# Solutions that cross halves, counts ahead of ranks, and two late pieces on POOL: one change to a delta-rule and expert kernel

## The chip, the cores and the metric

The kernel runs on one core of one Trainium2 chip. The metric is device time in microseconds. "Before" is the kernel without the change, "after" the one with it.

## The reference, cut to what matters

```python
# delta rule: batch 4, 8 heads, 768 steps, head dimension 48
k_n = k / (np.linalg.norm(k, axis=-1, keepdims=True) + 1e-06)
for t in range(S):
    y[:, :, t] = einsum('bhd,bhde->bhe', q[:, :, t], state)
    v_old = einsum('bhde,bhd->bhe', state, k_n[:, :, t])
    state += beta[:, :, t] * einsum('bhd,bhe->bhde', k_n[:, :, t], v[:, :, t] - v_old)
x = y.transpose(0, 2, 1, 3).reshape(3072, 384)
# dense layer: 384 -> 2048 -> 384
x = (np.maximum(x @ w_in, 0) ** 2) @ w_out
# one of 8 experts per token: 384 -> 1024 -> 384
logits = x @ w_gate
expert = argmax(logits, axis=1); gate = softmax(logits)[expert]
out[expert == e] = gate * (np.maximum(x @ w1[e], 0) @ w2[e])
```

## The kernel before, in words

The 768 steps are cut into 12 chunks of 64, two of which make a pair (`t` from 0 to 5; `par` tells the two apart). The 32 heads form 16 pairs of heads; of each, one head lies in rows 0 to 63 and one in rows 64 to 127, and the second eight pairs of heads (`g` = 1) lie the other way round. For a chunk the kernel forms the products of keys, inverts a triangular block matrix (VectorE, with small matmuls between), and then goes through a few stages of 32 small matmuls each on TensorE: `keys_on_state`, `solve` (the inverse TT times the right sides R, giving U), `update_state` (keys times U), `scores`, and the outputs. Each float32 matmul shows in the trace as two pieces. A matmul takes 64 rows of the array (where its inputs lie) and 64 columns (where its outputs land): a quadrant.

All of this is laid into the dense layer, whose blocks run all the time: six tiles of 512 tokens, 16 blocks each, and per block `up` (nine matmuls), relu and two squares on ScalarE, `block_lo` (h_l) on VectorE, `down` (nine matmuls). The dense layer of a tile follows its pair of chunks by one. The order is written out by hand: `lagging` cuts the loop over blocks into 32 slots a tile, two a block, and `delta_slot` of each engine says what it does in each slot. `front` holds TensorE's, VectorE's, ScalarE's, POOL's and SyncE's parts.

For the norms of the keys ScalarE squares them, VectorE sums the squares (`sum_squares`, slot 25), ScalarE takes the root (`roots`, slot 28) and VectorE makes the factors (`norms`, slot 29), one pair ahead.

After its dense layer a tile of tokens is routed: `gate_logits`, `choose` (the expert of each token), `ranks` (matmuls that count, for each token, those before it with the same expert: RK, and those of the whole tile: ADD), `count` and `places` on VectorE, `mark_spots` (here_x). After the last tile, `slots` makes the list by which tokens are gathered for the expert layer. Beside the last tile ScalarE and POOL split the first two experts' weights into a high and a low part (`expert_hi`, `expert_lo`, 16 pieces each).

A solve is written as follows, its outputs on the same rows as its inputs:

```python
for g in range(2):
    for i in range(8):
        for half in range(2):
            r, p = half_of(half ^ g), 8 * g + i
            last = pe.matmul(P[g][r, D * i:D * (i + 1)], TT[r, NP * par + p, :], R[r, p, :], ...)
    last.then_inc(sv_done, 1)
```

Of the kernel before, what the change touches and what calls it, by code (L numbers as in the profile page):

```python
# [8 lines left out]
ALU = mybir.AluOpType  # L9
# [30 lines left out]
FIRST = 8  # L40
LAG = 12
GROUPS = ((8, 10), (10, 18), (18, 26), (26, NSLOT))
NRING = 6
# [10 lines left out]
def delta_tiles(nc):  # L54


    with ExitStack() as space:
        def sb(name, shape):
            return space.enter_context(nc.sbuf_tensor(name, shape, F32))

        return dict(
            kT=[sb(f"kT{p}", [128, NP, C]) for p in range(2)], qT=sb("qT", [128, NP, C]),
            kk=[sb(f"kk{p}", [128, 2, NP, HC]) for p in range(2)],
            vv=sb("vv", [128, 2 * NP, D]), sq=sb("sq", [128, 2 * NP, D]), beta=sb("beta", [128, NCH, 2 * NP]),
            Lm=sb("Lm", [128, 2 * NP, HC]), MT=sb("MT", [128, NP, HC]), TT=sb("TT", [128, 2 * NP, HC]),
            blocks=[sb(n, [128, 2 * NP, BLK]) for n in ("blk", "Xt", "Xn")], C1=sb("C1", [128, NP, BLK]), XT=sb("XT", [128, (BLK + 1) * BLK]),
            prod=sb("prod", [128, BLK * BLK // 4]), R=sb("R", [128, NP, D]), U=sb("U", [128, NP, HC]),
            St=[sb(f"St{p}", [128, NP, HC]) for p in range(2)], y3=sb("y3", [128, TILE]),
            stril=[sb(f"stril{p}", [128, HC]) for p in range(2)], triu=[sb(f"triu{p}", [128, HC]) for p in range(2)],
            small=sb("small", [128, 10, 2 * NP]))  # L70

# [43 lines left out]
def front(nc, ctx, block, banks, routed, delta, dense, late, experts, kT_in, qT_in, k_in, v_in, beta_in, w_raw, w_gate, w1, w2, w_scratch, x1_scratch,  # L115
# [11 lines left out]
    def sem(name):  # L127
# [25 lines left out]
    full_l, full_u = x_raw[:, 0, 0:C], x_raw[:, 0, C:2 * C]  # L153
    ss, root, guard, rn, rn2, ng = (small[:, n, :] for n in range(6))
    norm, ngT = [small[:, 6 + p, :] for p in range(2)], [small[:, 8 + p, :] for p in range(2)]

# [11 lines left out]
        "acc_done", "x1T_done", "x1_done", "x1_out", "lgT_done", "lgT_copied", "lg_done"))  # L168
    r_consts, r_step, sh_done, exp_done, picked_done, ranked, gate_done, placed = (sem(x) for x in (
        "r_consts", "r_step", "sh_done", "exp_done", "picked_done", "ranked", "gate_done", "placed"))  # L170
    here_done, parts_done, listed, turn_done = (sem(x) for x in ("here_done", "parts_done", "listed", "turn_done"))
# [4 lines left out]
    consts, zeros, from_state, root_ready = sem("consts"), sem("zeros"), sem("from_state"), sem("root_ready")  # L176
    swapped = sem("swapped")
    sq_done, ss_done, root_done, norm_step, ng_done, nv_done = (sem(x) for x in (
# [16 lines left out]
    ADD = AUX[:, B * NE:B * NE + NE]  # L195
    LIST = ACC[0][:, 0:NS]
    LASTC = 2 * NCH - 1

# [28 lines left out]
    def block_cols(n):  # L227
        return slice(BLK * (n % 2), BLK * (n % 2 + 1))

    def pairs(g):  # L230
# [132 lines left out]
    def _(pool):  # L363
# [46 lines left out]
    def _(act):  # L410
# [64 lines left out]
        def copy_U(c, g):  # L475
            act.wait_ge(sv_done, 2 * c + g + 1)
            after(act, y_done, c)
            act.activation(U[:, pairs(g), 0:D], per_pair(P[g], D), ACT.Copy).then_inc(u_done, 1)

# [61 lines left out]
        def delta_slot(t, s):  # L541
# [109 lines left out]
    def _(dve):  # L651
        NST = 8

        def sum_squares(t):
            dve.wait_ge(sq_done, t + 1)
            after(dve, root_done, t)
            dve.tensor_reduce(ss, sq[:, :, :], AX.X, ALU.add).then_inc(ss_done, 1)

# [137 lines left out]
        def new_state(c, g):  # L796
            dve.wait_ge(su_done, c + 1)
            after(dve, y_done, c)
            after(dve, s_new, 2 * (c - 1) + g + 1)
            dve.tensor_tensor(St[(c + 1) % 2][:, pairs(g), 0:D], St[c % 2][:, pairs(g), 0:D], per_pair(P[g], D),  # L800
                              ALU.add).then_inc(s_new, 1)

        def mask_scores(c, g, banks=P):
            dve.wait_ge(m_done, c + 1)
            after(dve, y_done, c)
            dve.tensor_tensor(MT[:, pairs(g), :], per_pair(banks[g], HC), triu[c % 2][:, :].unsqueeze(1).broadcast_to([128, 8, HC]),
                              ALU.mult).then_inc(mt_done, 1)

# [53 lines left out]
        def count(t):  # L862
            dve.wait_ge(ranked, t + 1)
            then(dve.tensor_tensor(filled[(t + 1) % 2][:, :], filled[t % 2][:, :], ADD, ALU.add))

        def places(t):

            if t < NCH - 1:
# [3 lines left out]
            over = steps[:, 1:NCOL].unsqueeze(1).broadcast_to([128, B, NCOL - 1])  # L872
            then(dve.tensor_tensor(rank[:, :, :], RK.rearrange("p (b e) -> p b e", b=B),
                                   over_columns(filled[t % 2][:, :]), ALU.add))
# [60 lines left out]
        def delta_slot(t, s):  # L935
# [154 lines left out]
    def _(pe):  # L1090
# [16 lines left out]
        def scores(t, par, banks=P):  # L1107
# [9 lines left out]
            for i in range(8):  # L1117
                for g in range(2):
                    for half in range(2):
                        r, p = rows_of(half), 8 * g + i  # L1120
                        last = pe.matmul(banks[g][half_of(half ^ g), HC * i:HC * (i + 1)], kT[t % 2][r, p, cols],
                                         qT[r, p, cols], start=True, stop=True)
# [18 lines left out]
        def solve(t, par):  # L1141
# [44 lines left out]
        def outputs_of_chunk(t, par, banks=P):  # L1186
# [3 lines left out]
            pe.wait_ge(mt_done, 2 * c + 2)  # L1190
            for g in range(2):
                if g == 1:
                    pe.wait_ge(from_state, c + 1)
                for b, q in product(range(2), (0, 2, 1, 3)):
                    x, cols = q // 2, slice(HC * (4 * g + 2 * b + q % 2), HC * (4 * g + 2 * b + q % 2 + 1))
                    for half in range(2):
                        r, p = half_of(half ^ g), 8 * g + 4 * b + q
                        last = pe.matmul(banks[x][half_of(half ^ x), cols], U[r, p, :], MT[r, p, :], start=c == 0,  # L1198
                                         stop=c == 0 or g == b == q % 2 == 1)
                last.then_inc(y_done if g == 1 else from_state, 1)  # L1200

# [113 lines left out]
        def ranks(t):  # L1315
# [490 lines left out]
```

## Time and profile before

| | us |
|---|---|
| three runs | 931.85, 933.91, 935.74 (median 933.91) |
| the profiled execution | 935.84 |
| its span, first to last instruction | 934.1 |
| mean granted clock of TensorE | 0.981 of full speed |
| TensorE busy | 886.0 (95%) |
| VectorE, ScalarE, POOL busy | 466.5, 411.8, 194.2 |

The table says which engine has the least room. The rows further down come from four views: the chain of waits (what released each step of the work that ended last), the timeline (instructions in order, with the idle time ahead of each and what ended it), the totals, and the list of DMA issues.

### The profile page before, as it was taken

Reading aid. Unit: us, or ns where it says so; the run is one execution under the profiler, and the core shown is the slowest. Engines: PE = TensorE matmul, PEld = TensorE weight load, DVE = VectorE, ACT = ScalarE, POOL = GpSimd, SP = SyncE. Lnnn points to the kernel's source line nnn. Section 1 sums busy time; section 2 is a strip of 40 time slices with the busy share of each in tenths; the row PEclk is TensorE's granted clock in tenths of the full one; section 3 lists DMA queues with packets and bytes.
Section 4 is the critical chain, followed back from the end, with each engine's and each line's share of the span. In section 5 each row is a group of like instructions: output and inputs, shape, how many; then the busy total and the mean of one; then the engine's idle time right before and its main releaser. Section 6 shows DMA issues by size and latency. Waiting matters only on the chain.

```text
span 934.1 us, 27223 instructions
## 1 busy us (share of the span) xinstructions
PE 886.0 (95%) x10977; PEld 750.3 (80%) x10978; DVE 466.5 (50%) x970; ACT 411.8 (44%) x745; POOL 194.2 (21%) x146
## 2 busy tenths in 40 slices
PE   4578999999999999999999999979999999999998
PEld 4577778788878887878788887768989898898987
DVE  8999678745874587446732253352224232232221
ACT  4135754754465446543643465613332333333232
POOL 3000000000000000000000032517667460575211
PEclk9679999999999999989999999999999999999999
DMA  8009856653755366535553777318677452552100
GB/s 334 4 4 329 319 198 227 260 189 136 241 192 195 130 227 218 199 106 167 182 181 110 241 279 289 107 58 289 211 253 295 152 202 76 195 212 83 61 24 6
DMA packets 33153, 167.70 MB, mean 180 GB/s; under 512 B 4862, under 2 KB 8100, under 8 KB 27170
## 3 DMA queue, kind: packets, MB, share of 16 engines
q1 hardware_dynamic: 26402, 136.51, 41.1%
q0 software_dynamic: 6560, 29.70, 8.9%
q8 instruction: 75, 1.23, 0.5%
q14 instruction: 20, 0.16, 0.1%
q10 hardware_dynamic: 96, 0.10, 0.0%
HBM read 143.08 MB, written 23.40 MB: 178 GB/s over the span
## 4 chain that ended last, share of the span: by engine, by line
PE 85%; DVE 7%; issue 3%; ACT 2%; DMA 2%; POOL 1%; ACTq 0%; DVEq 0%; POOLq 0%
PE ACC L1292 7%; PE HP L1279 7%; PE ACC L1293 7%; PE ACC L1294 7%; PE HP L1281 6%; PE HP L1280 6%; PE HP L1669 5%; PE ACC L1700 4%; PE ACC L1701 4%; PE ACC L1702 4%; PE HP L1671 4%; PE HP L1670 4%; PE P L1156 3%; PE P L1680 3%; PE P L1198 1%
## 5 line engine op out<-in xcount | busy, mean ns | idle before, releaser
L401 POOL TENSOR_TENSOR we_l<-raw_e,we_h 128x768 fp32r<-128x768 f32 x16 | 29.7, 1872 | 567.8 <-ACT we_h L539 567.8
L505 ACT ACTIVATE relu<-HP 128x512 f32<-128x512 f32 x96 | 57.4, 598 | 196.7 <-PE HP L1281 196.7
L819 DVE TENSOR_TENSOR h_l<-h,h_h 128x512 fp32r<-128x512 f32 x96 | 66.4, 692 | 131.3 <-ACT h_h L513 131.0
L1292 PE MATMUL ACC<-h_h,ring 128*128 128x512 f32 x288 | 117.8, 409 | 2.8 <-DVE h_l L819 2.8
L1279 PE MATMUL HP<-x_h,ring 128*128 128x512 f32 x288 | 117.9, 410 | 1.6 <-DVE x_l L812 1.6
L1293 PE MATMUL ACC<-h_h,ring 128*128 128x512 f32 x288 | 113.3, 393 | 0.0
L1294 PE MATMUL ACC<-h_l,ring 128*128 128x512 f32 x288 | 113.0, 392 | 0.0
L1281 PE MATMUL HP<-x_l,ring 128*128 128x512 f32 x288 | 112.6, 391 | 0.0
L1280 PE MATMUL HP<-x_h,ring 128*128 128x512 f32 x288 | 112.6, 391 | 0.0
L1511 POOL TENSOR_TENSOR we_l<-raw_e,we_h 128x1536 fp32r<-128x1536 f32 (+2 forms) x24 | 84.1, 3524 | 20.3 <-DMA we_h<-in_w 19.9
L1613 DVE TENSOR_TENSOR hT_l<-P,hT_h 128x512 fp32r<-128x512 f32 x60 | 38.7, 686 | 93.6 <-ACT hT_h L1562 93.6
L1700 PE MATMUL ACC<-we_h,hT_h 128*128 x240 | 83.4, 347 | 0.0
L1701 PE MATMUL ACC<-we_l,hT_h 128*128 x240 | 80.9, 337 | 0.0
L1702 PE MATMUL ACC<-we_h,hT_l 128*128 x240 | 80.8, 337 | 0.0
L1669 PE MATMUL HP<-we_h,xT_h 128*128 x186 | 76.3, 410 | 3.6 <-DVE xT_l L1606 3.0
L1555 ACT ACTIVATE h_slot<-HP 128x512 f32<-128x512 f32 x62 | 37.0, 597 | 94.8 <-PE HP L1671 93.9
L1606 DVE TENSOR_TENSOR xT_l<-ACC,xT_h 128x384 fp32r<-128x384 f32 x31 | 17.3, 557 | 116.8 <-ACT xT_h L1549 116.8
L1671 PE MATMUL HP<-we_h,xT_l 128*128 x186 | 73.6, 396 | 0.0
L1670 PE MATMUL HP<-we_l,xT_h 128*128 x186 | 73.6, 396 | 0.0
L1292 PEld LDWEIGHTS ACC<-h_h,ring 128*128 128x128 f32 x288 | 54.4, 189 | 16.4 <-DVE h_l L819 3.7
L1279 PEld LDWEIGHTS HP<-x_h,ring 128*128 128x128 f32 x288 | 54.1, 188 | 16.6 <-issue 4.8
L1294 PEld LDWEIGHTS ACC<-h_l,ring 128*128 128x128 f32 x288 | 54.5, 189 | 11.9
(229 smaller groups left out, 1665.0 us busy)
## 6 DMA issues: line engine op xcount, KB each, us to landing
ring<-w_scratch SPq DMA_DIRECT2D x80, 768.0 KB, 4.5
raw_e<-in_w SPq DMA_DIRECT2D x16, 1536.0 KB, 6.6
w_scratch<-ring SPq DMA_DIRECT2D x16, 768.0 KB, 4.7
we_h<-in_w POOLq DMA_DIRECT2D x6, 1536.0 KB, 9.3
kT<-in_kT SPq DMA_DIRECT2D x6, 1024.0 KB, 7.8
kk<-in_k SPq DMA_DIRECT2D x6, 1024.0 KB, 6.8
qT<-in_qT SPq DMA_DIRECT2D x6, 1024.0 KB, 6.9
we_h<-in_w POOLq DMA_DIRECT2D x6, 1024.0 KB, 6.2
```

What stands on the lines that cost most here:

```text
L1279: pe.matmul(HP[n % 2][:, :], win_h[:, cols], x_h[:, k, :], start=k == 0, stop=False)
L1280: pe.matmul(HP[n % 2][:, :], win_l[:, cols], x_h[:, k, :], start=False, stop=False)
L1281: last = pe.matmul(HP[n % 2][:, :], win_h[:, cols], x_l[:, k, :], start=False, stop=k == KD - 1)
L1292: pe.matmul(ACC[m][:, :], wout_h[:, cols], h_h[n % 2][:, :], start=f == 0, stop=False)
L1293: pe.matmul(ACC[m][:, :], wout_l[:, cols], h_h[n % 2][:, :], start=False, stop=False)
L1294: last = pe.matmul(ACC[m][:, :], wout_h[:, cols], h_l[n % 2][:, :], start=False, stop=f == NF1 - 1)
L1669: pe.matmul(HP[n][:, :], xT_h[:, lhs], wh[:, cols], start=k == 0, stop=False)
L1670: pe.matmul(HP[n][:, :], xT_h[:, lhs], wl[:, cols], start=False, stop=False)
L1671: last = pe.matmul(HP[n][:, :], xT_l[:, lhs], wh[:, cols], start=False, stop=k == KD - 1)
L1700: pe.matmul(bank[:, 0:DM], h_hi, wh[:, cols], start=f == 0, stop=False)
L1701: pe.matmul(bank[:, 0:DM], h_hi, wl[:, cols], start=False, stop=False)
L1702: last = pe.matmul(bank[:, 0:DM], h_lo, wh[:, cols], start=False, stop=f == NF2 - 1)
```

## The change

**Solves.** From pair 3 on, the pairs of heads 4 to 7 of each eight write their solution to the other half of the rows and the other PSUM bank, and the solve takes the pairs in the order 0, 4, 1, 5, and so on. U then holds these heads in crossed halves; the keys for the state update are put in that layout on the host, and scores, masks, U's copies, state sums and outputs follow. Since the squares are taken from those keys, half of the sums of squares lie in the wrong half: two small DMAs on ScalarE's queue swap them, and the root waits for them. Roots and norms move by one slot. A solve signals once, at its end.

**Routing.** ADD is formed ahead of RK; for the last tile RK goes to a bank of its own, and `count` waits for ADD alone.

**POOL.** Before the last two of its 16 pieces POOL waits until five groups of here_x are marked.

```diff
+CROSS = 3
...
+    def crossing(t, p):
+        return p // 4 % 2 if t >= CROSS else 0
+    def home(t, p):
+        g, i = p // 8, p % 8
+        return (g ^ i // 4, 4 * g + i % 4) if t >= CROSS else (g, i)
...
         def expert_lo(i):
             pool.wait_ge(cast_done, i + 1)
+            if i == 2 * WE // PART - 2:
+                pool.wait_ge(here_done, NCH - 1)
...
         def roots(t):
             act.wait_ge(ss_done, t + 1)
+            after(act, ss_in, 32 * (t - CROSS + 1))
+        def cross_sums(t):
+            act.wait_ge(ss_done, t + 1)
+            for half in range(2):
+                act.dma_start(by_crossing(ss)[half_of(half), :, 1, :],
+                              ss_far[half_of(1 - half), :].rearrange("p (c q) -> p c q", q=4)).then_inc(ss_in, 16)
...
-            elif s == 28 and t + 2 < NCH:
+            elif s == 26 and t + 2 < NCH:
+                cross_sums(t + 2)
+            elif s == 29 and t + 2 < NCH:
                 roots(t + 2)
...
         def sum_squares(t):
-            dve.tensor_reduce(ss, sq[:, :, :], AX.X, ALU.add).then_inc(ss_done, 1)
+            if t < CROSS:
+                dve.tensor_reduce(ss, sq[:, :, :], AX.X, ALU.add).then_inc(ss_done, 1)
+            else:
+                after(dve, ss_in, 32 * (t - CROSS))
+                sides = sq[:, :, :].rearrange("p (c x q) d -> p c x q d", x=2, q=4)
+                dve.tensor_reduce(by_crossing(ss)[:, :, 0, :], sides[:, :, 0], AX.X, ALU.add)
+                dve.tensor_reduce(ss_far.rearrange("p (c q) -> p c q", q=4), sides[:, :, 1], AX.X,
+                                  ALU.add).then_inc(ss_done, 1)
...
         def count(t):
-            dve.wait_ge(ranked, t + 1)
+            dve.wait_ge(counted if t == NCH - 1 else ranked, t + 1)
...
-            elif s == 29 and t + 2 < NCH:
+            elif s == 30 and t + 2 < NCH:
                 norms(t + 2)
...
             for g in range(2):
-                for i in range(8):
+                for i in (0, 4, 1, 5, 2, 6, 3, 7):
                     for half in range(2):
                         r, p = half_of(half ^ g), 8 * g + i
-                        last = pe.matmul(P[g][r, D * i:D * (i + 1)], TT[r, NP * par + p, :], R[r, p, :],
-                                         start=True, stop=True)
-                last.then_inc(sv_done, 1)
+                        far = crossing(t, p)
+                        bank, col = (far, 4 * g + i % 4) if t >= CROSS else (g, i)
+                        last = pe.matmul(P[bank][half_of(half ^ g ^ far), D * col:D * (col + 1)], TT[r, NP * par + p, :],
+                                         R[r, p, :], start=True, stop=True)
+                if t < CROSS:
+                    last.then_inc(sv_done, 1)
+            if t >= CROSS:
+                last.then_inc(sv_done, 2)
...
         def update_state(t, par):
-                        r, p = half_of(half ^ g), 8 * g + i
-                        last = pe.matmul(P[g][half_of(half), D * i:D * (i + 1)], kk[t % 2][r, par, p, :], U[r, p, 0:D],
+                        p = 8 * g + i
+                        x, col = home(t, p)
+                        r = half_of(half ^ x)
+                        last = pe.matmul(P[x][half_of(half), D * col:D * (col + 1)], kk[t % 2][r, par, p, :], U[r, p, 0:D],
...
         def ranks(t):
-            pe.matmul(RK, upper[:, :], cols, start=True, stop=False)
+            for b in range(B):
+                last = pe.matmul(ADD, ones[:, :], cols[:, NE * b:NE * (b + 1)], start=b == 0, stop=b == B - 1)
+            last.then_inc(counted, 1)
+            order = RK if t < NCH - 1 else LAST_RK
+            pe.matmul(order, upper[:, :], cols, start=True, stop=False)
             for b in range(1, B):
-                pe.matmul(RK[:, NE * b:], ones[:, :], cols[:, 0:NE * (B - b)], start=False, stop=False)
-            for b in range(B):
-                last = pe.matmul(ADD, ones[:, :], cols[:, NE * b:NE * (b + 1)], start=False, stop=b == B - 1)
+                last = pe.matmul(order[:, NE * b:], ones[:, :], cols[:, 0:NE * (B - b)], start=False, stop=b == B - 1)
```

The scores use `home` as the state update does; `copy_U`, `new_state`, `mask_scores` and the outputs address the same layout in two blocks of four pairs.

How instructions move on their engines is seen in three places. TensorE, the first solve of pair 3, behind the up of a block; P0 and P1 are the two PSUM banks. Before:

```order
L1280 MATMUL HP1<-x_h,ring 128x512
L1281 MATMUL HP1<-x_l,ring 128x512
L1156 MATMUL P0<-R,TT 64x48 [waits l_done,r_done,tt_diag]
L1156 MATMUL P0<-R,TT 64x48 x15
L1156 MATMUL P1<-R,TT 64x48 x16
L1292 MATMUL ACC0<-h_h0,ring 128x512 [waits hl_done]
```

Now the first rows of the solve, which go on in this way to 32:

```order
L1343 MATMUL HP1<-x_h,ring 128x512
L1344 MATMUL HP1<-x_l,ring 128x512
L1213 MATMUL P0<-R,TT 64x48 [waits l_done,r_done,tt_diag]
L1213 MATMUL P0<-R,TT 64x48
L1213 MATMUL P1<-R,TT 64x48 x2
L1213 MATMUL P0<-R,TT 64x48 x2
L1213 MATMUL P1<-R,TT 64x48 x2
L1213 MATMUL P0<-R,TT 64x48 x2
```

The banks alternate in twos, where sixteen matmuls in a row went to one bank. ScalarE, the second half of the slots of pair 3, where the norms of pair 4 are made (small is the tile that holds sums and roots, TT<-P is copy_N). Before:

```order
L513 ACTIVATE h_h<-relu 128x512 [waits down_done]
L471 ACTIVATE TT<-P 32x16x32 [waits n_done]
L471 ACTIVATE TT<-P 32x16x32 x3
L505 ACTIVATE relu<-HP 128x512 [waits hh_done,up_done]
L511 ACTIVATE h<-relu 128x512 [waits hl_done,relu_done]
L513 ACTIVATE h_h<-relu 128x512 [waits down_done]
L428 ACT_TABLE_LOAD [waits ng_done]
L428 ACTIVATE small<-small 128x32 [waits ss_done]
```

Now:

```order
L549 ACTIVATE h_h<-relu 128x512 [waits down_done]
L459 DMA small<-small 64x4x4 [waits ss_done]
L459 DMA small<-small 64x4x4
L503 ACTIVATE TT<-P 32x16x32 [waits n_done]
L503 ACTIVATE TT<-P 32x16x32 x3
L541 ACTIVATE relu<-HP 128x512 [waits hh_done,up_done]
L547 ACTIVATE h<-relu 128x512 [waits hl_done,relu_done]
L549 ACTIVATE h_h<-relu 128x512 [waits down_done]
L453 ACT_TABLE_LOAD [waits ng_done,ss_in]
L453 ACTIVATE small<-small 128x32 [waits ss_done]
```

Two DMAs stand between the squares of a block and copy_N, and the table load ahead of the root waits for them (ss_in); the root keeps its place among the blocks. TensorE, the last tile's ranks (P<-ident and HP<-ident turn its outputs). Before:

```order
L1333 MATMUL P<-ident,x1T 128x128 [waits relu_done]
L1333 MATMUL P<-ident,x1T 128x128 x5
L1321 MATMUL AUX<-picked,upper 128x32 [waits picked_done]
L1323 MATMUL AUX<-picked,ones_sq 128x24
L1323 MATMUL AUX<-picked,ones_sq 128x16
L1323 MATMUL AUX<-picked,ones_sq 128x8
L1325 MATMUL AUX<-picked,ones_sq 128x8 x4
L1333 MATMUL HP<-ident,x1T 128x128 x6
```

Now:

```order
L1398 MATMUL P<-ident,x1T 128x128 x5
L1385 MATMUL AUX<-picked,ones_sq 128x8 [waits picked_done]
L1385 MATMUL AUX<-picked,ones_sq 128x8 x3
L1388 MATMUL ACC<-picked,upper 128x32
L1390 MATMUL ACC<-picked,ones_sq 128x24
L1390 MATMUL ACC<-picked,ones_sq 128x16
L1390 MATMUL ACC<-picked,ones_sq 128x8
L1398 MATMUL HP<-ident,x1T 128x128 x6
```

The four matmuls of the counts come first, and the ranks go to another bank.

## Rows read from the trace of the kernel before

**Rows 1.** The page's first part: busy us (share of the span) xinstructions per engine.

```profile
PE 886.0 (95%) x10977; PEld 750.3 (80%) x10978; DVE 466.5 (50%) x970; ACT 411.8 (44%) x745; POOL 194.2 (21%) x146
```

**Rows 2.** The chain that ended last, 296 to 330: start us, us, what.

```profile
297.01 2.00 PE P L1156 x64
...
304.97 1.08 PE P L1172 x64
...
312.00 1.08 PE P L1136 x64
```

**Rows 3.** Timeline of TensorE, 404 to 420: start, us, engine, line, what [idle before].

```profile
414.80 3.44 PE L1156 MATMUL P<-R,TT 64*64 64x48 f32 x60 [1.85 <-issue]
```

**Rows 4.** Timeline of ScalarE, 268 to 286 and 295 to 304 (last row).

```profile
276.71 0.62 ACT L513 ACTIVATE h_h<-relu 128x512 fp32r<-128x512 f32 x1
...
281.24 0.60 ACT L505 ACTIVATE relu<-HP 128x512 f32<-128x512 f32 x1 [1.63 <-PE HP L1281]
...
283.04 1.28 ACT L428 ACT_TABLE_LOAD   x1
...
285.32 0.60 ACT L505 ACTIVATE relu<-HP 128x512 f32<-128x512 f32 x1 [0.76 <-PE HP L1281]
...
298.74 0.85 ACT L478 ACTIVATE U<-P 128x384 f32<-128x384 f32 x2
```

**Rows 5.** Timeline of VectorE, 268 to 286 and 284 to 296.

```profile
277.36 0.69 DVE L819 TENSOR_TENSOR h_l<-h,h_h 128x512 fp32r<-128x512 f32 x1 [0.45 <-ACT h_h L513]
...
287.42 0.69 DVE L819 TENSOR_TENSOR h_l<-h,h_h 128x512 fp32r<-128x512 f32 x1 [0.22 <-PE ACC L1294]
```

**Rows 6.** Timeline of VectorE, 558.8 to 563 and 578 to 632.

```profile
559.02 0.19 DVE L846 TENSOR_TENSOR shifted<-AUX,top 128x32 f32<-128x32 f32 x1
559.25 1.53 DVE L848 TENSOR_SCALAR equal<-shifted 128x32 f32<-128x32 f32 x1
...
603.13 4.21 DVE L888 TENSOR_SCALAR here_x<-spots,spot,token 128x128 fp32r<-128x128 f32 x4
607.26 0.68 DVE L819 TENSOR_TENSOR h_l<-h,h_h 128x512 fp32r<-128x512 f32 x1
607.86 1.10 DVE L888 TENSOR_SCALAR here_x<-spots,spot,token 128x128 fp32r<-128x128 f32 x4
...
612.69 0.18 DVE L848 TENSOR_SCALAR equal<-shifted 128x32 f32<-128x32 f32 x1
...
614.69 0.16 DVE L864 TENSOR_TENSOR filled<-filled,AUX 128x8 f32<-128x8 f32 x1 [0.44 <-PE AUX L1325]
```

**Rows 7.** Timeline of ScalarE and its DMA issues (ACTq), 66 to 74.

```profile
68.94 2.13 ACTq L252 DMA_DIRECT2D x_raw<-y  x3
```

**Rows 8.** Timeline of TensorE, 283 to 293.

```profile
291.32 0.50 PE L1292 MATMUL ACC<-h_h,ring 128*128 128x512 f32 x1
```

**Rows 9.** DMA: queues (packets, MB, share), issues (KB, median us to landing).

```profile
q10 hardware_dynamic: 96, 0.10, 0.0%
...
x1T<-in_w_raw SPq DMA_DIRECT2D x8, 384.0 KB, 8.7
...
x_raw<-y ACTq DMA_DIRECT2D x3, 32.0 KB, 2.2
```

**Rows 10.** Timeline of POOL, 549 to 565 and 578 to 632.

```profile
558.90 3.65 POOL L401 TENSOR_TENSOR we_l<-raw_e,we_h 128x768 fp32r<-128x768 f32 x2 [0.56 <-ACT we_h L539]
...
603.08 3.66 POOL L401 TENSOR_TENSOR we_l<-raw_e,we_h 128x768 fp32r<-128x768 f32 x2 [0.43 <-ACT we_h L539]
```

**Rows 11.** Timeline of ScalarE, 578 to 632.

```profile
605.73 0.61 ACT L513 ACTIVATE h_h<-relu 128x512 fp32r<-128x512 f32 x1
```

**Rows 12.** Timeline of TensorE, 600 to 632.

```profile
607.99 0.50 PE L1292 MATMUL ACC<-h_h,ring 128*128 128x512 f32 x1 [1.42 <-DVE h_l L819]
...
613.60 0.28 PE L1321 MATMUL AUX<-picked,upper 128*128 128x32 f32 x1
...
614.07 0.59 PE L1325 MATMUL AUX<-picked,ones_sq 128*128 128x8 f32 x4
```

More of the change, by code:

```diff
@@ L69, in delta_tiles @@
             stril=[sb(f"stril{p}", [128, HC]) for p in range(2)], triu=[sb(f"triu{p}", [128, HC]) for p in range(2)],
-            small=sb("small", [128, 10, 2 * NP]))
+            small=sb("small", [128, 11, 2 * NP]))
 def dense_tiles(nc):
@@ L154, in front @@
     ss, root, guard, rn, rn2, ng = (small[:, n, :] for n in range(6))
+    ss_far = small[:, 10, 0:NP]
     norm, ngT = [small[:, 6 + p, :] for p in range(2)], [small[:, 8 + p, :] for p in range(2)]
@@ L168, in front @@
         "acc_done", "x1T_done", "x1_done", "x1_out", "lgT_done", "lgT_copied", "lg_done"))
-    r_consts, r_step, sh_done, exp_done, picked_done, ranked, gate_done, placed = (sem(x) for x in (
-        "r_consts", "r_step", "sh_done", "exp_done", "picked_done", "ranked", "gate_done", "placed"))
+    r_consts, r_step, sh_done, exp_done, picked_done, ranked, counted, gate_done, placed = (sem(x) for x in (
+        "r_consts", "r_step", "sh_done", "exp_done", "picked_done", "ranked", "counted", "gate_done", "placed"))
     here_done, parts_done, listed, turn_done = (sem(x) for x in ("here_done", "parts_done", "listed", "turn_done"))
@@ L176, in front @@
     consts, zeros, from_state, root_ready = sem("consts"), sem("zeros"), sem("from_state"), sem("root_ready")
-    swapped = sem("swapped")
+    swapped, ss_in = sem("swapped"), sem("ss_in")
     sq_done, ss_done, root_done, norm_step, ng_done, nv_done = (sem(x) for x in (
@@ L196, in front @@
     LIST = ACC[0][:, 0:NS]
+    LAST_RK = ACC[1][:, 0:B * NE]
     LASTC = 2 * NCH - 1
@@ L228, in block_cols, with by_crossing, homed, by_four @@
         return slice(BLK * (n % 2), BLK * (n % 2 + 1))
+    def crossing(t, p):
+        return p // 4 % 2 if t >= CROSS else 0
+    def by_crossing(sums):
+        return sums.rearrange("p (c x q) -> p c x q", x=2, q=4)
+    def home(t, p):
+        g, i = p // 8, p % 8
+        return (g ^ i // 4, 4 * g + i % 4) if t >= CROSS else (g, i)
+    def homed(tile, x):
+        return tile.rearrange("p (n q) d -> p n q d", q=4)[:, slice(1, 3) if x else slice(0, 4, 3)]
+    def by_four(bank, width):
+        return bank[:, 0:8 * width].rearrange("p (n q d) -> p n q d", n=2, q=4)
     def pairs(g):
@@ L477, in copy_U @@
             after(act, y_done, c)
-            act.activation(U[:, pairs(g), 0:D], per_pair(P[g], D), ACT.Copy).then_inc(u_done, 1)
+            if c < 2 * CROSS:
+                act.activation(U[:, pairs(g), 0:D], per_pair(P[g], D), ACT.Copy).then_inc(u_done, 1)
+            else:
+                act.activation(U[:, :, 0:D].rearrange("p (g x q) d -> p x g q d", x=2, q=4)[:, g], by_four(P[g], D),
+                               ACT.Copy).then_inc(u_done, 1)
         def copy_y(t, par, x, banks=P):
@@ L799, in new_state @@
             after(dve, s_new, 2 * (c - 1) + g + 1)
-            dve.tensor_tensor(St[(c + 1) % 2][:, pairs(g), 0:D], St[c % 2][:, pairs(g), 0:D], per_pair(P[g], D),
-                              ALU.add).then_inc(s_new, 1)
+            new, old = (St[n % 2][:, :, 0:D] for n in (c + 1, c))
+            if c < 2 * CROSS:
+                dve.tensor_tensor(new[:, pairs(g), :], old[:, pairs(g), :], per_pair(P[g], D), ALU.add).then_inc(s_new, 1)
+            else:
+                dve.tensor_tensor(homed(new, g), homed(old, g), by_four(P[g], D), ALU.add).then_inc(s_new, 1)
         def mask_scores(c, g, banks=P):
@@ L805, in mask_scores @@
             after(dve, y_done, c)
-            dve.tensor_tensor(MT[:, pairs(g), :], per_pair(banks[g], HC), triu[c % 2][:, :].unsqueeze(1).broadcast_to([128, 8, HC]),
-                              ALU.mult).then_inc(mt_done, 1)
+            mask = triu[c % 2][:, :].unsqueeze(1)
+            if c < 2 * CROSS:
+                dve.tensor_tensor(MT[:, pairs(g), :], per_pair(banks[g], HC), mask.broadcast_to([128, 8, HC]),
+                                  ALU.mult).then_inc(mt_done, 1)
+            else:
+                dve.tensor_tensor(homed(MT[:, :, :], g), by_four(banks[g], HC),
+                                  mask.unsqueeze(1).broadcast_to([128, 2, 4, HC]), ALU.mult).then_inc(mt_done, 1)
         def rows_lo(t):
@@ L872, in places @@
             over = steps[:, 1:NCOL].unsqueeze(1).broadcast_to([128, B, NCOL - 1])
-            then(dve.tensor_tensor(rank[:, :, :], RK.rearrange("p (b e) -> p b e", b=B),
+            dve.wait_ge(ranked, t + 1)
+            then(dve.tensor_tensor(rank[:, :, :], (RK if t < NCH - 1 else LAST_RK).rearrange("p (b e) -> p b e", b=B),
                                    over_columns(filled[t % 2][:, :]), ALU.add))
@@ L1120, in scores @@
                         r, p = rows_of(half), 8 * g + i
-                        last = pe.matmul(banks[g][half_of(half ^ g), HC * i:HC * (i + 1)], kT[t % 2][r, p, cols],
+                        x, col = home(t, p)
+                        last = pe.matmul(banks[x][half_of(half ^ x), HC * col:HC * (col + 1)], kT[t % 2][r, p, cols],
                                          qT[r, p, cols], start=True, stop=True)
@@ L1190, in outputs_of_chunk @@
             pe.wait_ge(mt_done, 2 * c + 2)
-            for g in range(2):
-                if g == 1:
+            for near in range(2):
+                if near == 1:
                     pe.wait_ge(from_state, c + 1)
-                for b, q in product(range(2), (0, 2, 1, 3)):
+                for n, q in product(range(2), (0, 2, 1, 3)):
+                    g, b = (near ^ n, n) if t >= CROSS else (near, n)
                     x, cols = q // 2, slice(HC * (4 * g + 2 * b + q % 2), HC * (4 * g + 2 * b + q % 2 + 1))
                     for half in range(2):
-                        r, p = half_of(half ^ g), 8 * g + 4 * b + q
+                        r, p = half_of(half ^ near), 8 * g + 4 * b + q
                         last = pe.matmul(banks[x][half_of(half ^ x), cols], U[r, p, :], MT[r, p, :], start=c == 0,
-                                         stop=c == 0 or g == b == q % 2 == 1)
-                last.then_inc(y_done if g == 1 else from_state, 1)
+                                         stop=c == 0 or near == n == q % 2 == 1)
+                last.then_inc(y_done if near == 1 else from_state, 1)
         def outputs(t, par):
@@ L1774, in exchanged, with by_position @@
         return np.concatenate([a[:NP // 2], a[NP // 2:, ::-1]])
-    def by_position(a, width):
+    def by_position(a, width, cross=NCH):
         out = np.zeros((NCH, 2, HC, 2, NP, width), np.float32)
         out[..., :D] = exchanged(a.reshape(NP, 2, NCH, 2, HC, D)).transpose(2, 1, 4, 3, 0, 5)
+        for p in range(NP):
+            if p // 4 % 2:
+                out[cross:, :, :, :, p] = out[cross:, ::-1, :, :, p].copy()
         return out
```

4 lines of the change are left out of this document (3 added, 1 removed).

## The prediction

> **What bounds the kernel now.** I read the totals first. TensorE is busy for 886.0 us, 95% of the span, VectorE for 50% and ScalarE for 44% [rows 1]. So what counts is TensorE's own work, and the few places where it stands still. I then looked along the chain of waits for small matmuls that are dearer than their like. Three lines of the recurrence issue 64 pieces with 48 columns at a time: solve (L1156), update_state (L1172), keys_on_state (L1136). A solve takes 2.00 us of the chain, an update 1.08 and keys on state 1.08 [rows 2]. That is 31 ns from piece to piece against 17. By the code, a solve's matmuls use two quadrants of the array (each half of the rows to the same half of the outputs) and one PSUM bank for sixteen matmuls in a row; those of the other two lines pass over four quadrants and both banks in turn. Each solve stands on the chain whole: the next dense matmul starts when it ends.
>
> One solve, the second of pair 4, is odd: after four pieces TensorE waits 1.85 us for nothing that the profile shows, and the other 60 pieces take 3.44 us [rows 3]. At the pace of the other solves 60 pieces take 1.88, so 1.85 + 3.44 - 1.88 = 3.4 us are lost there, at least. Nothing in the change addresses it.
>
> The last place is the end of the dense layer, where POOL, VectorE and TensorE meet; see the tail below.
>
> **The solves.** Pairs of chunks 3, 4 and 5 hold six solves, 32 matmuls (64 pieces) each. The change adds and removes none; it alternates banks in twos and sends half of them to the other half of the outputs. Their order of quadrants and banks is then that of keys_on_state, with the shape of update_state. So I take 1.09 us, the 1.08 rounded up, for 2.00: 0.91 saved six times, **-5.46 us**. Bounds: nothing (2.00 stays) and 0.92 each.
>
> The first half of a solve no longer signals alone, so ScalarE's first copy of U must wait for the whole solve. In pair 3 the solve starts at 297.01 and would end by 298.1; ScalarE reaches that copy at 298.74, behind its relu and squares [rows 4]. It costs nothing as long as those take longer than the solve.
>
> Scores and update_state keep their 32 matmuls, but their order of banks and quadrants turns over once in the middle, where four pieces follow on quadrants just used. At worst these go at 31 ns instead of 17: 0.056 us, 11 times (six scores, five updates), 0.6 us; at best nothing. Each still has a free neighbour, so I take a third, **+0.2**. The copies of U, the masks and the state sums move as many elements as before, half of them in two blocks per row; their engines are not on the chain there, so zero.
>
> **The swapped sums.** For pairs 3 to 5 the keys lie crossed, so half of the sums of squares must change halves. VectorE reduces in two instructions instead of one; behind them come scale_values and a block's h_l, which waited 0.45 us for ScalarE anyway [rows 5], and a short instruction of VectorE takes some 0.2 us [rows 6]. So zero. ScalarE gains two DMA issues ahead of copy_N. Its only three such issues took 2.13 us together, 0.71 each [rows 7]; two are 1.42, and the relu behind copy_N had 1.63 us of idle time ahead of it [rows 4]. Zero again, with 0.2 to spare.
>
> Then ScalarE's square root waits for the landing. The sums can leave at about 277.4 (when the square that starts at 276.71 is done), the table load ahead of the root started at 283.04, and the next relu had 0.76 us to spare [rows 4]. So a landing of up to 5.7 us delays nothing. VectorE's norms and a block's h_l follow the root; that h_l is ready at 288.11, and TensorE comes to its matmuls at 291.32 [rows 5, 8]. These 3.2 us more make it 8.9 until TensorE waits. The nearest landings are 2.2 us (ScalarE's own queue, 32 KB) and 8.7 us (384 KB behind other loads in the opening) [rows 9]. The first is nearest: same queue, between places of SBUF, little data. Zero, and zero at 8.7 too. Moving the roots from slot 28 to 29 and the norms from 29 to 30 passes no other instruction of their engines.
>
> **The tail.** VectorE's fourth here_x group takes 4.21 us from 603.13, the fifth 1.10 [rows 6], and POOL's last two pieces run from 603.08 to 606.74 [rows 10]. That VectorE waits for POOL is seen earlier too: equal takes 1.53 us beside a POOL piece and 0.18 without one, while the difference from PSUM (shifted) takes 0.19 beside one [rows 6, 10]. So the last h_l starts at 607.26, although ScalarE gave its input at 605.73 + 0.61 = 606.34 [rows 11], and TensorE waits 1.42 us, until 607.99 [rows 12]. With the two pieces held back until the fifth group is marked, the fourth takes 1.1 us, h_l starts at 606.37, and the down starts 0.89 earlier: **-0.89 us**. What is late next is ScalarE's chain of relu and squares, which keeps the rest of TensorE's wait. Behind POOL's new wait only the gathers are queued, and they wait for the routing anyway.
>
> The two pieces then run from about 608.15 to 611.8. VectorE's copy, maximum and difference from PSUM don't mind; its first operation that would, equal, comes at 612.69 - 0.89 = 611.80 [rows 6]. That is a tie: if POOL is slower, it costs up to some 0.3 us. I take zero.
>
> Counts ahead of ranks: TensorE's eight small matmuls start at 613.60, and the four for the counts are the last, from 614.07 [rows 12]; VectorE starts filled at 614.69, after 0.44 us of waiting for them [rows 6], so it was free at 614.25. With the counts first, four matmuls end by about 614.2, and VectorE starts at 614.28: **-0.41**, between nothing and 0.44. From there VectorE's chain runs to the slot lists, and the expert layer moves up with it. In the five earlier tiles the new order saves nothing, since VectorE still waits for all eight.
>
> **Sum.** -5.46 + 0.2 - 0.89 - 0.41 = -6.56. The profiled execution took 935.84 us (934.1 of span and 1.7 around it) and would take 929.3. It stands 1.93 us above the median of the three runs, 933.91; from that median I get **927.3 us**, 0.7% less. What a measurement of this kernel can tell from no change is about 0.5%, 4.7 us: the line lies at 929.2.
>
> **Rivals.** (a) *Half the pace.* The two matmuls of a pair still write one bank one after the other, and perhaps only every second step overlaps. Then a solve takes 1.55, the six give 2.7, and the time is 933.9 - 2.7 + 0.2 - 1.3 = 930.1. Against it: keys_on_state has that very order, and goes at 17 ns [rows 2].
> The Trainium skill, page "TensorEngine Tiling (Array Packing)", section "Instruction Overhead", speaks for this side: it gives a matmul an overhead of some 60 cycles, so that one column takes as long as sixty. By that page 64 pieces could not take under some 1.6 us (an estimate, 25 ns each at 2.4 GHz), the six solves would give 2.4 us, and the kernel would take some 930.4. The trace disagrees for lines of this shape: 1.08 us for 64 pieces.
>
> (b) *The solve stays at 2.00 us*, because something in TT or R, not quadrants and banks, sets its pace: only the tail is left, 932.6 us. Nothing in the profile shows such a cause, and update_state's tiles have the same shapes.
>
> (c) *One more stall* like that of [rows 3], since instructions are now used up faster in six places: 927.3 + 3.4 = 930.7. For it: it struck in a solve. Against it: the lines that already go at 17 ns show none. The reverse, that the stall of now is missing, gives 923.9.
>
> (d) *The sums land late*, and the change loses. Each of the two DMAs moves 256 runs of 16 bytes, where the three of 2.2 us moved 32 packets each (96 on that queue in all [rows 9]). If landing grew with that number, it would take 2.2 x 8 = 17.6 us, 8.7 past the 8.9 that are covered, in three places: +26, some 953 us. It decides from 8.9 us on. Against it: 384 KB land in 8.7 us even in the crowded opening [rows 9].
>
> **Chances.** Forecast 0.78, (a) 0.08, (b) 0.05, (c) 0.05, (d) 0.04. The range reaches from 923.9, the forecast without the stall, to 931.5, which takes in (a), (c) and the worst of the small terms (+0.4 at the turns, +0.3 at equal, +0.4 without the counts); (b), (d) and some scatter are left out. Of the forecast 0.72 lies under 929.2 and 0.06 above it; with (a) to (c) no change gets 0.24, and slower is (d), 0.04.
>
> **What would show it.** Six solves of 1.1 us on the chain and the other six at 2.0; keys, scores and updates still at 1.1; no idle time of ScalarE ahead of the three square roots on the new DMAs; the here_x group near 603 at 1.1 us and TensorE's wait behind it halved; filled some 0.03 us behind the reciprocal. A solve above 1.3 us, or a relu of the dense layer late behind a root, makes the prediction wrong.

## The result and the profile after

The kernel with the change took **929.25 us** (median of 20 runs, 925.77 to 932.23), the kernel before, run beside it on the same chip, 936.16 (20 runs, 931.1 to 942.66). The ratio is 0.9921, with a 95% interval of 0.9902 to 0.9940: faster by 0.8%. The forecast was 927.3 us from a base of 933.91, a gain of 6.6 us; the two medians lie 6.9 apart, and the interval reaches from 5.6 to 9.2. Two later sets gave 928.85 (12 runs, ratio 0.9923 [0.9890, 0.9957]) and 928.38 (6 runs, 0.9894 [0.9846, 0.9941]), some 7 and 10 us less by their ratios.

The profiled execution took 927.17 us, with a span of 925.4 where it was 934.1. The first part of its page:

```profile
PE 879.9 (95%) x10977; PEld 744.6 (80%) x10978; DVE 464.6 (50%) x973; ACT 412.5 (45%) x745; POOL 194.4 (21%) x146
```

TensorE has the same 10977 instructions as in [rows 1] and is busy for 6.1 us less. The solve's group in the totals by line (out<-in, pieces | busy us, mean ns | idle ahead of it) stood at 28.1 us before:

```profile
L1213 PE MATMUL P<-R,TT 64*64 64x48 f32 x768 | 21.5, 227 | 4.9 <-ACT TT L503 2.9 <-issue 1.8
```

So the solves alone lost 6.6 us. The chain that ended last, with the lines of [rows 2] among it (start, us, what):

```profile
226.48 2.00 PE P L1213 x64
...
295.30 1.08 PE P L1213 x64
...
302.34 1.08 PE P L1234 x64
...
309.37 1.08 PE P L1191 x64
...
317.77 1.08 PE P L1213 x64
...
385.65 1.08 PE P L1213 x64
...
410.28 1.14 PE P L1213 x57
...
479.66 1.08 PE P L1213 x64
...
500.77 0.71 PE P L1213 x36
501.59 0.67 PE P L1213 x25
```

The last solve of pair 2 still takes 2.00. Of the six solves of pairs 3 to 5 four take 1.08, as update_state (L1234) and keys_on_state (L1191) do, and those did not get dearer. The second solve of pair 4 takes 1.14 behind a standstill, and the last solve comes in two parts and takes 1.49 until the next matmul starts.

To see where the rest went, I compared the starts of all TensorE matmuls, which are the same in number and order in both traces. The table is worked out from them: the time between two matmuls after, less the time between the same two before.

| place (us of the kernel before) | after less before, us |
|---|---|
| two solves of pair 3 | -0.92, -0.92 |
| first solve of pair 4 | -0.93 |
| second solve of pair 4, with its standstill | -2.31 |
| two solves of pair 5 | -0.92, -0.51 |
| all stretches between these solves, apart from the two standstills | 0.00 to -0.07 each |
| wait ahead of the last down, 606 to 608 | -0.86 |
| counts, 617 to 622 | -0.43 |
| standstills of TensorE: near 267 gone, near 460 new | -1.1, +0.96 |
| landing of the first gathered rows, 622 to 632 | +0.59 |
| a wait for POOL at 812 gone | -0.62 |
| the opening and the pairs 0 to 2 | -0.66 |

The six solves come to -6.5, tail and counts to -1.3, the last four rows to -0.8. Three of these four differ from run to run: experiment 1, whose solves don't cross, stands still at that place near 460 too (1.62 us); a third profile of the change waits 0.80 us for POOL near 805; and in the opening the kernels of before and of experiment 1, alike up to there, lie 0.9 us apart. For the landing it is open (last section).

### The profile page after: what moved, and what is told of

Its sections match the earlier page's. It is cut to its first block, busy times and chain, and to the rows that moved or that the text cites. A ratio compares the mean times of both kernels' runs of the same rounds, so it can differ in the third digit from the quotient of the medians.

```text
span 925.4 us, 27238 instructions
## 1 busy us (share of the span) xinstructions
PE 879.9 (95%) x10977; PEld 744.6 (80%) x10978; DVE 464.6 (50%) x973; ACT 412.5 (45%) x745; POOL 194.4 (21%) x146
## 3 DMA queue, kind: packets, MB, share of 16 engines
q8 instruction: 75, 1.23, 0.5%
q10 hardware_dynamic: 1728, 0.12, 0.1%
## 4 chain that ended last, share of the span: by engine, by line
PE 86%; DVE 8%; issue 3%; ACT 1%; DMA 1%; ACTq 0%; POOL 0%; DVEq 0%; POOLq 0%
PE ACC L1355 7%; PE HP L1342 7%; PE HP L1344 7%; PE HP L1343 7%; PE ACC L1356 7%; PE ACC L1357 7%; PE HP L1734 5%; PE HP L1736 5%; PE HP L1735 5%; PE ACC L1765 5%; PE ACC L1766 5%; PE ACC L1767 5%; PE P L1745 3%; PE P L1213 2%; PE P L1261 1%
## 5 line engine op out<-in xcount | busy, mean ns | idle before, releaser
L1636 ACT ACTIVATE rows<-ACC 128x384 f32 (+1 forms) x31 | 15.2, 491 | 110.4 <-PE ACC L1767 110.4
```

## The experiments

Where no count of runs is given, a time is that of a single execution; otherwise it is a median. Single times of the change spread over 6.5 us and those of the kernel before over more, so a single time settles nothing here, and these experiments are read from their traces. Shifts inside a kernel are worked out as in the table, against the profile after.

**1. Banks without quadrants.** The kernel before, in which only the order of banks changes: from pair 3 on, two matmuls to one bank, two to the other; every solution stays in its own half.

```diff
-for g in range(2):
-    for i in range(8):
+for g, i in product(range(2), range(8)) if t < 3 else [(g, i) for i in range(8) for g in range(2)]:
```

> The kernel before, but from pair 3 on the solves take their matmuls so that the two PSUM banks alternate in twos; every matmul keeps its own half of the outputs, so only two quadrants are used, and one signal is sent at the end. Quadrant theory (what counts is that four quadrants take turns): the six solves stay at 2.0 us. Bank theory (what counts is that two matmuls in a row go to another bank): 1.1 us. Rival: both are needed in part, some 1.5 us. With bank theory the time is that of before less some 5 us; the tail is as before.

It took 937.59 us beside a single 942.25 of the kernel before; that gap is within the spread. Its chain, from pair 3 on:

```profile
296.21 2.00 PE P L1155 x64
```

The other solves of pairs 3 to 5 take 2.00 to 2.12 too, but for the one with the standstill. Alternating banks alone gives a solve nothing; it needs the quadrants.

**2. Quadrants in longer runs.** The kernel with the change, but the pairs of heads of a solve in plain order: sixteen pieces in a row at the same two quadrants, not four.

```diff
-                for i in (0, 4, 1, 5, 2, 6, 3, 7):
+                for i in range(8):
```

> The kernel after, but a solve takes its pairs of heads in plain order, so that eight matmuls in a row stay in one bank and on two quadrants before they cross. Theory (the turns count, not the crossing as such): the six solves fall back to 1.9 to 2.0 us, all else as after: some 5 us over after. Rival (the crossing is enough, since the array looks further ahead): 1.1 us.

931.91 us. The chain:

```profile
296.20 1.44 PE P L1213 x64
```

1.44 us, neither 2.0 nor 1.1: both theories missed. With only three changes of quadrants, 0.56 of the 0.92 us is already there. So the pace is not set from one matmul to the next alone. A run between the two was to show how it depends on the length:

```diff
-                for i in (0, 4, 1, 5, 2, 6, 3, 7):
+                for i in (0, 1, 4, 5, 2, 3, 6, 7):
```

> The kernel with the change, but the solve takes the pairs of heads in the order 0, 1, 4, 5, 2, 3, 6, 7: four matmuls (eight pieces) in a row at the same two quadrants, where the change has two and the plain order, measured at 1.44 us a solve, has eight. Theory (a few pieces of work wait their turn ahead of each quadrant, so each change of quadrants saves a fixed time: three changes saved 0.56 us of 2.00, 0.19 each): seven changes save up to 1.3, more than there is to save, so 1.1 us a solve. Rival (a solve's time goes with the share of matmuls that follow on their own quadrants: 2.00 with no change, 1.44 with three, 1.08 with fifteen): about 1.25 us, on the line between 1.44 and 1.08.

932.51 us in its one execution. The chain:

```profile
296.94 1.12 PE P L1213 x63
```

1.12 us with seven changes of quadrants: the proportional theory (1.25) falls, and the theory of a fixed saving per change gave the time, 1.1. That the saving per change is fixed is not shown: three changes saved 0.56 us, seven 0.88 and fifteen 0.92, so it only shows that few changes bring nearly all. That work waits its turn ahead of each quadrant, so that two quadrants still work off theirs while the next two are fed, would explain it; the runs show the durations, not the queue. Whether four quadrants would also do within one bank was not tried: in all these orders the bank changes together with the quadrants.

**3. POOL as before.** The change without POOL's new wait.

```diff
-            if i == 2 * WE // PART - 2:
-                pool.wait_ge(here_done, NCH - 1)
```

> The kernel after without POOL's wait ahead of its last two pieces. Theory: the fourth here_x group takes some 4.2 us again instead of 1.1, TensorE waits 1.4 us for the last h_l instead of 0.6, and the routing comes 0.9 us later relative to the last up. Rival (the here_x groups were slow for another reason): the group stays at 1.1 us.

930.28 us. VectorE's timeline (start, us, engine, line, what, [idle before]):

```profile
597.84 4.20 DVE L940 TENSOR_SCALAR here_x<-spots,spot,token 128x128 fp32r<-128x128 f32 x4
601.96 0.68 DVE L870 TENSOR_TENSOR h_l<-h,h_h 128x512 fp32r<-128x512 f32 x1
602.56 1.11 DVE L940 TENSOR_SCALAR here_x<-spots,spot,token 128x128 fp32r<-128x128 f32 x4
```

That is [rows 6] again, and the down behind it comes 0.89 us later. The 0.89 reaches the end of the routing whole: from the last h_l to the list of tokens (ids) VectorE needs 16.03 us with the wait and 16.02 without. Behind it, in this pair of profiles, 0.6 of the 0.89 is lost again, since the gathered rows land in 3.61 us here and in 4.21 with the change; the last section comes back to that.

**4. Counts behind the ranks.** The change with the counts' matmuls last again, and `count` waiting for all eight.

```diff
-            dve.wait_ge(counted if t == NCH - 1 else ranked, t + 1)
+            dve.wait_ge(ranked, t + 1)
```

> The kernel after with the counts behind the ranks again and waited for with them, the ranks of the last tile still in their own bank. Theory: filled starts some 0.4 us behind the reciprocal instead of right behind it, and the lists come 0.4 us later. Rival (VectorE's chain behind it has slack): filled is later but the slot list is not.

929.58 us. The same wait as in [rows 6] is back, and with it 0.44 us; from filled to the list of tokens VectorE needs 9.05 us with either order, so the rival (slack behind filled) falls:

```profile
608.43 0.16 DVE L917 TENSOR_TENSOR filled<-filled,AUX 128x8 f32<-128x8 f32 x1 [0.44 <-PE AUX L1389]
```

**5. The swap late.** The two DMAs stand right ahead of the root (slot 29) instead of in slot 26.

```diff
-            elif s == 26 and t + 2 < NCH:
-                cross_sums(t + 2)
             elif s == 29 and t + 2 < NCH:
+                cross_sums(t + 2)
                 roots(t + 2)
```

> The kernel after, but the sums are sent right ahead of the roots instead of three slots earlier, so that their landing (2.7 us in the profile of after) lies bare on ScalarE. Theory (what the prediction counted as cover, 0.76 us on ScalarE and 3.2 more on TensorE's side): the square roots end 2 to 3 us later, the relu behind each is some 2 us late, VectorE's norms and h_l follow, and TensorE still waits for none of it: time as after within 0.5 us in the trace. Rival (there is no such cover): TensorE waits some 2 us in three places, some 6 us over after.

938.62 us: the theory that the room covers it fell, and each of the three places lost some 2.35 us (the first some 3.1, since behind its wait a down ran at 0.63 us a matmul). ScalarE's timeline in pair 3:

```profile
286.55 0.60 ACTq L459 DMA_DIRECT2D small<-small  x1
...
287.18 0.64 ACTq L459 DMA_DIRECT2D small<-small  x1
293.45 1.28 ACT L453 ACT_TABLE_LOAD   x1 [5.75 <-DMA small<-small]
```

and TensorE's:

```profile
297.95 0.50 PE L1354 MATMUL ACC<-h_h,ring 128*128 128x512 f32 x1 [1.90 <-DVE h_l L871]
```

TensorE waits 1.90 us here and 0.30 ahead of the next solve. Of ScalarE's 5.75 us TensorE loses 2.35 in all, so 3.4 were covered; the prediction counted 3.2 behind a late root, and the expectation 0.76 more. The room is nearly as it was read; the landing is not. The trace gives 4.0 to 6.9 us to landing (median 5.8) where the change has 2.4 to 2.9. The views show what it meets. The DMA view of this kernel between 286 and 295 us (busy tenths of the DMA engines in 40 equal slices; queues with packets, MB, share of 16 engines; issues with KB each and us to landing):

```profile
DMA  9999799779978988968975799886542919958799
...
q1 hardware_dynamic: 470, 2.86, 85.4%
q10 hardware_dynamic: 544, 0.01, 3.4%
...
ring<-w_scratch SPq DMA_DIRECT2D x2, 768.0 KB, 6.9
small<-small ACTq DMA_DIRECT2D x2, 4.0 KB, 5.1
```

and of the kernel with the change, where the swap goes, between 274 and 283:

```profile
DMA  6400020130000014000941969999999999989999
...
q1 hardware_dynamic: 288, 1.80, 53.7%
q10 hardware_dynamic: 544, 0.01, 3.0%
...
ring<-w_scratch SPq DMA_DIRECT2D x2, 768.0 KB, 5.5
qT<-in_qT SPq DMA_DIRECT2D x1, 1024.0 KB, 6.9
small<-small ACTq DMA_DIRECT2D x2, 4.0 KB, 2.8
```

The same 544 packets land in half the time. In the change the DMA engines are nearly idle for some 4 us from the issue on; in this run they are 60% busy or more for the first 4 us. That this traffic makes the landing late is read from the two views; no run changed the traffic alone. So slot 26 is right for the room, and probably for the quiet moment too.

**6. Crossing from pair 2 on,** `CROSS = 2`, with the sums of pair 2 swapped while pair 1 runs, and its root and norms some slots later.

> The crossing from pair 2 on: the sums of pair 2 are swapped in the slots of pair 1, with its root and norms one slot later. Theory (each solve gives 0.9 us as long as the swap is covered): two more solves at 1.1 us, 1.8 us under after, 0.2%. Rival (pair 2's norms are needed soon after, and VectorE has little room there): the norms come late and hold up the scaling of the blocks, so that nothing is left of the gain or more is lost.

929.41 us (12 runs, ratio 0.9917 [0.9882, 0.9953]), the change itself 928.85 beside it: no gain. The two solves of pair 2 go down to 1.08 us as expected, but in pair 1 TensorE now waits:

```profile
131.48 1.16 PE L1247 MATMUL P<-qT,St 48*64 48x64 f32 x64 [2.66 <-DVE R L840]
```

This wait is 0.37 us in the change. The late norms push VectorE's work for R, and 2.3 us are lost where 1.8 are won.

**7 and 8. POOL off the earlier choice as well.** In tile 4, equal still takes 1.53 us and rank 1.79 beside POOL, and TensorE waits 0.72 us for picked. Here POOL's fifth piece waits for that choice too, first with `CROSS = 2`, then with the change as it is.

```diff
+            if i == 4:
+                pool.wait_ge(picked_done, NCH - 1)
             if i == 2 * WE // PART - 2:
                 pool.wait_ge(here_done, NCH - 1)
```

> The same, and POOL's fifth piece waits until the experts of the fifth tile are chosen, so that none of its pieces runs beside that choice. Theory (VectorE waits for whole POOL pieces there too, 1.5 and 1.8 us for instructions of 0.2): equal and rank take 0.2 us each, TensorE no longer waits 0.7 us for picked: 0.7 to 1 us less than with the crossing from pair 2 alone. Rival (the held pieces then collide with other work of VectorE): nothing is gained.

> The kernel with the change, and POOL's fifth piece also waits until tile 4's choice is made. Theory (POOL's pieces hold VectorE back): equal and rank of tile 4 take 0.18 us each instead of 1.53 and 1.79, TensorE's wait of 0.72 us for picked goes, POOL's later pieces still end before anybody waits for them: 0.7 us less in the profile between 510 and 606 us, some 928.2 us beside 928.9. Rival: the four pieces that are held back fall on VectorE's work behind the choice (places, here_x) and give the 0.7 back: no difference.

929.73 us (12 runs) for the first, beside 929.41 without POOL's second wait (experiment 6); 928.42 (6 runs) for the second, beside 928.38 of the change. VectorE's timeline of the second:

```profile
550.48 0.18 DVE L903 TENSOR_SCALAR equal<-shifted 128x32 f32<-128x32 f32 x1
550.70 0.19 DVE L904 TENSOR_TENSOR rank<-equal,back 128x32 f32<-128x32 f32 x1
...
553.42 2.25 DVE L874 TENSOR_TENSOR h_l<-h,h_h 128x512 fp32r<-128x512 f32 x1 [2.09 <-ACT h_h L551]
```

Locally the theory holds: 0.18 and 0.19 us, and 1.04 us less on TensorE between 510 and 606 (1.06 in the first), although a block's h_l now takes 2.25 beside POOL where 0.69 is its own time. In the total no gain is seen. In the profile it went at the start of the expert layer, where two things were dearer than in the profile after: the gathered rows landed in 4.61 us instead of 4.21, and from 622 to 626 us TensorE ran at a granted clock of 0.61 instead of 1.00. The clock of that stretch varies between runs of the same kernel (0.57 in the second profile of the change), the landing was 4.21 to 4.34 in its three; so whether 1 us stays in the mean is open. No version here beats the change by more than can be measured.

## Why the prediction was right, point by point

**The solves**, -5.46 forecast, 0.91 each: the four that no standstill touches gave 0.92, 0.92, 0.93 and 0.92. The second of pair 4 gave 2.31, the last of pair 5 only 0.51; together -6.5. The mechanism was right; the sizes of these two were not. The prediction took the odd solve's cost as untouched, and its 1.85 us of standing still did come back. TensorE's timeline:

```profile
410.28 1.14 PE L1213 MATMUL P<-R,TT 64*64 64x48 f32 x60 [1.84 <-issue]
411.35 0.73 PE L1355 MATMUL ACC<-h_h,ring 128*128 128x512 f32 x1
411.87 0.63 PE L1356 MATMUL ACC<-h_h,ring 128*128 128x512 f32 x1
```

But the 60 pieces behind it took 1.14 us instead of the 3.44 of [rows 3]. The windows view shows when they are slow (window, us, busy us of PE, PEld, DVE, ACT and POOL, granted clock, DMA share, GB/s). Before:

```profile
414.80:418.30 3.50, 3.50 (x61) 3.41 (x60) 0.44 (x1) 0.50 (x2) 0.00 (x0) 0.50 0.02 5
418.30:422.00 3.70, 3.70 (x10) 2.89 (x11) 0.00 (x0) 0.48 (x1) 0.00 (x0) 0.55 0.00 0
```

After:

```profile
408.30:412.30 4.00, 2.16 (x67) 1.79 (x65) 0.69 (x1) 2.50 (x5) 0.00 (x0) 0.89 0.09 29
412.30:416.00 3.70, 3.70 (x43) 2.88 (x44) 0.00 (x0) 0.41 (x2) 0.00 (x0) 0.65 0.00 0
```

Behind this standstill the granted clock falls to 0.50, the lower of the two levels (1.2 GHz). Before, it was low through the pieces of the solve and through most of the down behind it. With the change it was still 1.00 while the pieces ran (410.28 to 411.40) and 0.50 for the down alone (411.50 to 414.80); the down goes at 0.63 us a matmul in both, where 0.39 is usual. So 1.4 us of the 2.31 come from the clock, and that is luck of this profile: over the three profiles of the change this solve with its standstill took 3.23, 2.09 and 3.93 us, where it took 5.54 before and 4.78 in experiment 1, whose solves don't cross. In the second of the three TensorE stood still for 0.71 us only, and the clock did not fall.

The last solve gave less than forecast in every profile that has the order of the change: 1.23 to 1.53 us in nine of them, 1.49 in this one, slower from the same place on each time, its 36th piece. In experiment 1 it took 2.12 instead of 2.00, and was slower there too. What holds it is open. By the prediction's own sign, a solve above 1.3 us, this one speaks against it.

**The halves' common signal** costs nothing, as forecast: the solve ends at 296.38, and ScalarE comes to its copy later, straight from the squares (in five of the six solves; in the one with the standstill it waits):

```profile
297.03 0.85 ACT L513 ACTIVATE U<-P 128x384 f32<-128x384 f32 x2
```

**The turn in the middle of scores and updates**, +0.2 forecast: nothing. The stretches between the solves kept their length. This term was mis-sized, and the runs of experiment 2 suggest why: a short run on quadrants just used costs next to nothing. With eight pieces in a row a whole solve still took 1.12.

**The swapped sums**, zero forecast: zero. ScalarE's timeline in pair 3:

```profile
274.44 0.63 ACT L547 ACTIVATE h<-relu 128x512 f32<-128x512 f32 x1
274.45 0.60 ACTq L459 DMA_DIRECT2D small<-small  x1
274.98 0.62 ACT L549 ACTIVATE h_h<-relu 128x512 fp32r<-128x512 f32 x1
275.08 1.57 ACTq L459 DMA_DIRECT2D small<-small  x1
276.70 2.40 ACT L503 ACTIVATE TT<-P 32x512 f32<-32x512 f32 x4 [1.10 <-issue]
279.54 0.60 ACT L541 ACTIVATE relu<-HP 128x512 f32<-128x512 f32 x1 [0.44 <-PE HP L1344]
...
281.34 1.28 ACT L453 ACT_TABLE_LOAD   x1
```

The two issues took 0.60 + 1.57 = 2.17 us, not 1.42, but half of that lies beside the squares, which the prediction had not seen could be: ScalarE lost 1.10, and the relu still has 0.44 of the 1.63 us of [rows 4] to spare. The table load starts without a wait. The landing took 2.4 to 2.9 us, near the row that was taken as nearest, 2.2 [rows 9].

**The tail**, -0.89: -0.86 in the profile, 0.89 when undone. VectorE's and POOL's timelines:

```profile
595.85 1.11 DVE L942 TENSOR_SCALAR here_x<-spots,spot,token 128x128 fp32r<-128x128 f32 x4
599.10 0.69 DVE L872 TENSOR_TENSOR h_l<-h,h_h 128x512 fp32r<-128x512 f32 x1 [2.14 <-ACT h_h L549]
...
604.53 0.18 DVE L901 TENSOR_SCALAR equal<-shifted 128x32 f32<-128x32 f32 x1
...
605.91 0.18 DVE L913 RECIPROCAL gate<-total 128x4 f32<-128x4 f32 x1
606.08 0.16 DVE L917 TENSOR_TENSOR filled<-filled,AUX 128x8 f32<-128x8 f32 x1
```

```profile
600.97 3.62 POOL L425 TENSOR_TENSOR we_l<-raw_e,we_h 128x768 fp32r<-128x768 f32 x2 [5.59 <-DVE here_x L942]
```

The tie at equal went well: POOL ends at 604.59, equal starts at 604.53 and takes its 0.18. **The counts**, -0.41: -0.43, and 0.44 when undone; filled follows the reciprocal without a wait.

**The rivals.** (a) Half the pace, 1.55: not with the order of the change; 1.44 came with a coarser one. The Trainium skill, page "TensorEngine Tiling (Array Packing)", section "Instruction Overhead", would have given no less than some 1.6 us a solve, by an estimate that sets its 60 cycles a matmul one behind the other; the trace disagrees, with 1.08. The same page, section "Key Properties", says that different tiles of the array can load weights and multiply in parallel; the trace agrees, since the solve got faster only when it went over four quadrants. (b) Another cause for the 2.00: excluded by the 1.08. (c) One more standstill: one came, one went, and that is a matter of the run. (d) The landing grows with the number of runs: hardly. The queue's count rose to 1728 packets from the 96 of [rows 9], 272 for each of the six DMAs, which landed in 2.7 us where 32 packets took 2.2. What makes it late in experiment 5 is, by its DMA view, other traffic.

The absolute time came out 1.95 us above the forecast, within its range. The base moved by more than that, 2.25: 20 runs of the kernel before gave 936.16 where the three shown had 933.91. That the gains, 6.6 forecast and 6.9 measured, lie so close is in part luck: in the profiles the parts of the change come to -7.8, with the 1.4 us from the clock that nobody forecast and the 0.4 us missing at the last solve, and the interval of the measured gain is 3.6 us wide.

## What to carry to other kernels

Where small matmuls fill only a quadrant of the array, compare the time per piece of like lines; a line that is dearer than its like may only stand in a poor order of quadrants, and here it was enough to change quadrants, and with them banks, every four matmuls. If that needs data in the other half of the rows, a swap of two times 4 KB cost nothing here when it was issued well ahead and at a moment when the DMA engines were nearly idle. A piece of work on POOL that nobody waits for yet is best placed where VectorE has nothing on the chain.

## What the runs showed of the hardware that was not expected

- **TensorE stands still at fixed places of its program.** With nothing that the profile shows to wait for, it stops in the same places of the same program, for a different time in each run. In the change, over three profiled executions: near 267 us 0, 0.92 and 0.62 us; in the second solve of pair 4 1.84, 0.71 and 1.82; near 460 us 0.97, 1.56 and 0.94. The second place shows in all thirteen profiles, with 0.71 to 1.85 us. What it waits for is open. In the stretch around the second of these places, in both kernels, the queues that the profile calls instruction moved three packets, which would fit a late supply of instructions, but no run tested it.
- **A few changes of quadrants bring nearly the whole saving**: a solve takes 2.00 us with none, 1.44 with three, 1.12 with seven, 1.08 with fifteen.
- **The landing of the first gathered rows** (the chain runs through POOL's second gather) is 3.61 to 3.63 us in the three profiles without POOL's wait (before, experiments 1 and 3) and 4.21, 4.34 and 4.31 in the three of the change. But experiments 2 and 5 and the two runs with `CROSS = 2` have that wait too, and there it took 3.62 to 3.70. So the wait alone does not bring the 0.6 us; whether the change costs them or the run does is open.
- **ScalarE's DMA issues run beside its own arithmetic**: the first issue starts at 274.45, while a square runs from 274.44 to 275.07.
